# Zeros and noise in attention, w1b ahead of W2, and split indirect additions

## The edit

The zeros are written in four DMAs between the copies of attention's last batch, in place of two after it, and in a layout in which each partition writes consecutive rows. The noise is loaded to a tile of its own in that batch. All w1b matrices are loaded before W2. Each indirect addition becomes two, of 256 columns each, on a view of the output with half rows; the two halves have a semaphore each, and follow only their own predecessor. Row tables carry two indices for that. The spreading of G goes to three queues (6, 5 and 5 DMAs) in place of two (8 and 8), with GpSimd's part after its first two gathers. The first tile's products start on the first half of W2's chunks when that half is split. Declarations, the row tables' widths and semaphore counts that follow from this are left out here.

```diff
         Gs = at(10, 0, SLOT).bitcast(F16).rearrange("p (j e n) -> p j e n", j=4, e=E)
+        SPREAD = [[(0, 0), (0, 1), (0, 2), (0, 3), (2, 0), (2, 1)], [(1, 0), (1, 1), (1, 2), (1, 3), (3, 0)],
+                  [(2, 2), (2, 3), (3, 1), (3, 2), (3, 3)]]
+        def spread_g(r, j):
+            return (Gs[r * Q:(r + 1) * Q, j].rearrange("p e n -> p (e n)"),
+                    G16[j * Q:(j + 1) * Q, r % 2].rearrange("p e n -> p (e n)"))
...
                     load_early(b, m)
+                if last and m == 1:
+                    sp.dma_start(noise_sb, noise.rearrange("(t p) e -> p t e", p=P)).then_inc(noise_loaded, 16)
...
             sp.wait_ge(scores_done, PAIRS)
-            sp.dma_start(noise_sb, noise.rearrange("(t p) e -> p t e", p=P)).then_inc(noise_loaded, 16)
             load_a(6)
...
-            for e in range(E - 1):
+            for e in range(E):
                 load_b(e)
             sp.wait_ge(perm_ready, 1)
             used_a(9)
             load_w2(0)
-            load_b(E - 1)
             sp.wait_ge(listed, 1)
...
             sp.wait_ge(ghi_ready, E)
-            for r in (0, 2):
-                for j in range(4):
-                    sp.dma_start(Gs[r * Q:(r + 1) * Q, j].rearrange("p e n -> p (e n)"),
-                                 G16[j * Q:(j + 1) * Q, 0].rearrange("p e n -> p (e n)")).then_inc(gs_loaded, 16)
+            for r, j in SPREAD[0]:
+                sp.dma_start(*spread_g(r, j)).then_inc(gs_loaded, 16)
             sp.wait_ge(w2_loaded[1], 16)
...
                 if k == E - 1:
-                    sp.wait_ge(gs_loaded, 16 * 16)
+                    sp.wait_ge(gs_loaded, 16 * 11)
+                    sp.wait_ge(gs_spread, 16 * 5)
                 for n in range(4):
-                    sp.wait_ge(added, 16 * (6 * (k - 2) + n + 1))
+                    sp.wait_ge(added[1], 16 * (6 * (k - 2) + n + 1))
                     own = slice(n * (FT // 4), (n + 1) * (FT // 4))
...
+            def zero_out(n):
+                flat = out.rearrange("(p i) (h n) -> p (i h) n", p=P, h=2)
+                own = slice(n * flat.shape[1] // 4, (n + 1) * flat.shape[1] // 4)
+                pool.dma_start(flat[:, own], zeros[:, :].unsqueeze(1).to_broadcast(
+                    [P, own.stop - own.start, 256])).then_inc(out_zeroed, 16)
             reorder(0, 0)
             reorder(0, 1)
             nc.gpsimd.memset(zeros[:, :], 0.0).then_inc(dz, 1)
             nc.gpsimd.memset(trow[:, :], 0.0).then_inc(dz, 1)
             pool.wait_ge(dz, 3)
-            nc.gpsimd.iota(trow[:, ROW - 1:ROW].bitcast(I32), [[0, 1]], base=N, channel_multiplier=1
+            nc.gpsimd.iota(trow[:, ROW - 2:ROW].bitcast(I32), [[1, 2]], base=2 * N, channel_multiplier=2
                            ).then_inc(const_ready, 1)
...
                     spread_memv(*((b, m - 2) if m >= 2 else (b - 1, m + PPB - 2)), b * PPB + m + 1)
+                    if b == B - 1 and m >= 1:
+                        zero_out(m - 1)
             spread_memv(B - 1, PPB - 2, PAIRS)
+            zero_out(3)
             spread_memv(B - 1, PPB - 1, PAIRS)
-            pool.wait_ge(scores_done, PAIRS)
-            rows = out.shape[0] // P
-            for h in range(2):
-                pool.dma_start(out.rearrange("(i p) n -> p i n", p=P)[:, :, h * 256:(h + 1) * 256],
-                               zeros[:, :].unsqueeze(1).to_broadcast([P, rows, 256])).then_inc(out_zeroed, 16)
             pool.wait_ge(const_ready, 2)
...
-                if i:
-                    pool.wait_ge(added, i * 16)
                 pool.wait_ge(y2_scaled, i + 1)
-                pool.indirect_dma_start(
-                    out=out, out_offset=bass.IndirectOffsetOnAxis(ap=tab[:, i, ROW - 1:ROW].bitcast(I32), axis=0),
-                    in_=ysb[i % RING], in_offset=None, compute_op=ALU.add).then_inc(added, 16)
+                for h in range(2):
+                    if i:
+                        pool.wait_ge(added[h], i * 16)
+                    pool.indirect_dma_start(
+                        out=out.rearrange("r (h c) -> (r h) c", h=2),
+                        out_offset=bass.IndirectOffsetOnAxis(
+                            ap=tab[:, i, ROW - 2 + h:ROW - 1 + h].bitcast(I32), axis=0),
+                        in_=ysb[i % RING][:, h * (DM // 2):(h + 1) * (DM // 2)], in_offset=None,
+                        compute_op=ALU.add).then_inc(added[h], 16)
             AHEAD = 8
             pool.wait_ge(spare_stored, 16)
             pool.wait_ge(rows_stored, 16)
             pool.wait_ge(slot_row_ready, 1)
-            for i in range(AHEAD):
+            gather(0)
+            gather(1)
+            pool.wait_ge(ghi_ready, E)
+            pool.wait_ge(glo_ready, E)
+            for r, j in SPREAD[2]:
+                pool.dma_start(*spread_g(r, j)).then_inc(gs_spread, 16)
+            for i in range(2, AHEAD):
                 gather(i)
-            pool.wait_ge(out_zeroed, 32)
+            pool.wait_ge(out_zeroed, 64)
             for i in range(TILES):
                 add(i)
                 if i + AHEAD < TILES:
                     gather(i + AHEAD)
-            pool.wait_ge(added, 16 * TILES)
+            for h in range(2):
+                pool.wait_ge(added[h], 16 * TILES)
...
-            def tile(i, par, last=False, early=False):
+            def tile(i, par, last=False, early=False, first=False):
                 expert = place_of(i)
                 if not last:
                     spread(i + 1, 1 - par)
                     following = expert_of(i + 1)
                 if not early:
                     pe.wait_ge(y2_scaled, i - 1)
-                pe.wait_ge(w2_ready, expert + 1)
+                if first:
+                    pe.wait_ge(w2_half, 1)
+                else:
+                    pe.wait_ge(w2_ready, expert + 1)
                 pe.wait_ge(relu_act, 2 * i + 1)
                 down(i, par, expert, ((0, 0), (0, 1)), range(4))
+                if first:
+                    pe.wait_ge(w2_ready, 1)
                 pe.wait_ge(relu_act, 2 * i + 2)
...
             pe.wait_ge(te_ready, 1)
-            pe.wait_ge(gs_loaded, 16 * 16)
+            pe.wait_ge(gs_loaded, 16 * 11)
+            pe.wait_ge(gs_spread, 16 * 5)
             spread(0, 0)
             hidden(0, 0, expert_of(0))
-            tile(0, 0, early=True)
+            tile(0, 0, early=True, first=True)
             tile(1, 1, early=True)
...
                 if not early:
-                    act.wait_ge(added, (i - RING + 1) * 16)
+                    for h in range(2):
+                        act.wait_ge(added[h], (i - RING + 1) * 16)
                 act.wait_ge(y2_done, i + 1)
...
             act.wait_ge(glo_ready, E)
-            for r in (1, 3):
-                for j in range(4):
-                    act.dma_start(Gs[r * Q:(r + 1) * Q, j].rearrange("p e n -> p (e n)"),
-                                  G16[j * Q:(j + 1) * Q, 1].rearrange("p e n -> p (e n)")).then_inc(gs_loaded, 16)
+            for r, j in SPREAD[1]:
+                act.dma_start(*spread_g(r, j)).then_inc(gs_loaded, 16)
...
                     last.then_inc(w2_ready, 1)
+                elif k == 0:
+                    last.then_inc(w2_half, 1)
```

More of the change, by code:

```diff
@@ L38, in attention_moe_moe @@
     TILES = 2 * N // P + E - 1
-    ROW = NS + 2
+    ROW = NS + 3
     SCALE = float(D) ** -0.5
@@ L76, in attention_moe_moe @@
         pid = sb("pid", [P, 2])
+        noise_in = sb("noise_in", [P, NT * E])
         ps = ctx.enter_context(nc.psum_tensor("ps", [P, 8, 512], F32))
@@ L140, in attention_moe_moe @@
         nl, tmp, oh0 = [grid(lflat, i) for i in range(3)]
-        noise_sb = grid(at(11, SLOT - 256, RT), 0)
+        noise_sb = grid(noise_in, 0)
         noise_q, nl_q, tmp_q = [x.rearrange("p (j n t) e -> p n t j e", j=4, n=2) for x in (noise_sb, nl, tmp)]
@@ L251, in attention_moe_moe @@
         w2_ready = sem("w2_ready")
+        w2_half = sem("w2_half")
         w2_peak = sem("w2_peak")
@@ L270, in attention_moe_moe @@
         gs_loaded = sem("gs_loaded")
+        gs_spread = sem("gs_spread")
         kw_zeroed = sem("kw_zeroed")
@@ L328, in attention_moe_moe @@
         y2_scaled = sem("y2_scaled")
-        added = sem("added")
+        added = [sem(f"added{h}") for h in range(2)]
         noise_loaded = sem("noise_loaded")
@@ L593, in _ @@
             for kk in range(2):
-                nc.gpsimd.iota(crow[:, :, kk, ROW - 1].bitcast(I32), [[P, NT]], base=0, channel_multiplier=1
-                               ).then_inc(const_ready, 1)
+                nc.gpsimd.iota(crow[:, :, kk, ROW - 2:ROW].bitcast(I32), [[2 * P, NT], [1, 2]], base=0,
+                               channel_multiplier=2).then_inc(const_ready, 1)
             pool.wait_ge(const_ready, 9)
@@ L1416, in _ @@
                 link(V.tensor_reduce(posf.rearrange("p (t k) -> p t k", k=2)[:, :, kk], tmp, AX, ALU.add))
-            dve.wait_ge(out_zeroed, 32)
+            dve.wait_ge(out_zeroed, 64)
```

## What the kernel has to compute

```python
# per chunk of 32 queries: 8 memory keys and a window of 56 keys
a = softmax(scale * q_c @ k_full.T); out[:, :, c_start:c_end] = a @ v_full
...
logits = x @ phi                       # soft mixture: 32 slots
d = softmax over tokens; slot_input = d.T @ x
slot_out[e] = relu(slot_input[e] @ w1[e]) @ w2[e]
x = softmax over slots(logits) @ slot_out
...
logits = x @ w_gate                    # top-2 mixture
noisy_logits = logits + log1p(exp(x @ w_noise)) * noise
top2 = the two largest; top2_w = softmax(their logits)
out = zeros
for e, k: out[mask] += top2_w[mask, k] * (relu(x[mask] @ w1[e]) @ w2[e])
```

## Baseline

| | us |
|---|---|
| median of 3 runs | 652.79 (649.62 to 653.08) |
| profiled execution, own time | 652.11 |
| its span in the profile | 650.0 |
| attention's last product ends | about 162 |
| last DMA wait of the soft mixture ends (L812) | 234.98 |
| last DMA wait of `first_layer` ends (L875) | 290.80 |
| first product with W2 (L931) | 317.34 |
| last addition issued (L615) | 639.19 |
| issue to landing of the zeros, 3,200 KB each, 2 DMAs | 17.8 |
| issue to landing of an addition | 4.7 to 5.1 |
| from one tile's products to the next, in most of the loop | 5.68 |

### Profiler output for the unedited kernel

The page is one execution under the profiler, slowest core; times in us unless marked ns, Lnnn a source line. Parts: engine busy times, 40 slices in busy tenths (PEclk is TensorE's granted clock), DMA queues, the critical chain, the costliest instruction groups (busy, mean ns, idle before and its releaser), DMA issues.

```text
span 650.0 us, 15639 instructions
## 1 busy us (share of the span) xinstructions
PE 552.1 (85%) x5340; PEld 341.5 (53%) x5341; DVE 346.0 (53%) x593; ACT 259.2 (40%) x559; POOL 241.2 (37%) x203
## 2 busy tenths in 40 slices
PE   4889999998787566641599999999999999999992
PEld 3789889997354243330254454545455445544440
DVE  5367787775621016847666655666555666321220
ACT  2577788873210002202134443434434344433440
POOL 2465545546000000012145454544455445544221
PEclk9789999997798777775599999999999999999996
DMA  5689999632999999995245564545464553333332
GB/s 142 209 223 249 267 270 261 169 93 64 332 340 400 395 400 408 404 367 129 44 99 117 84 147 84 133 76 124 84 143 81 123 101 52 52 50 39 45 48 32
DMA packets 92635, 111.81 MB, mean 172 GB/s; under 512 B 33216, under 2 KB 58720, under 8 KB 92592
## 3 DMA queue, kind: packets, MB, share of 16 engines
q1 hardware_dynamic: 80624, 87.27, 41.8%
q0 software_dynamic: 11584, 22.89, 21.3%
q10 hardware_dynamic: 384, 1.05, 0.8%
HBM read 87.27 MB, written 21.82 MB: 168 GB/s over the span
## 4 chain that ended last, share of the span: by engine, by line
PE 71%; DMA 14%; SPq 6%; DVE 4%; issue 2%; ACT 1%; POOL 0%; DVEq 0%; ACTq 0%; POOLq 0%
PE ps L931 44%; DMA arena<-in_moe_w_dram 13%; SPq L422 5%; PE ps L656 4%; PE ps L922 4%; PE ps L668 4%; PE ps L701 4%; PE ps L672 4%; PE ps L731 3%; PE ps L712 2%; PE ps L687 2%; PE ps L875 1%; DMA out_dram<-comb,arena 1%; DVE arena L1510 1%; DVE stat L1480 1%
## 5 line engine op out<-in xcount | busy, mean ns | idle before, releaser
L931 PE MATMUL ps<-arena 128*128 x1320 | 301.1, 382 | 4.0 <-issue 2.7
L931 PEld LDWEIGHTS ps<-arena 128*128 128x128 f16 x1320 | 126.1, 98 | 144.1 <-issue 12.2
L1545 DVE SCALAR_TENSOR_TENSOR arena<-ps,arena 128x1024 f16<-128x1024 f32 x55 | 67.3, 1224 | 143.6 <-ACT arena L1121 143.6
L1121 ACT ACTIVATE arena<-ps 128x512 f16<-128x512 f32 x110 | 59.7, 594 | 138.3 <-PE ps L922 138.3
L615 POOL DMA_INDIRECT out_dram<-arena x27 | 49.6, 1838 | 75.4 <-ACT arena L1133 40.7
L606 POOL DMA_INDIRECT arena<-slot_rows,zeros x55 | 56.6, 1029 | 54.7 <-DMA arena<-slot_rows,zeros 21.9
L615 POOL DMA_INDIRECT out_dram<-logits,arena x14 | 26.8, 1913 | 51.5 <-ACT logits L1133 34.2
L615 POOL DMA_INDIRECT out_dram<-comb,arena x14 | 24.0, 1717 | 36.8 <-DMA out_dram<-logits,arena 20.3
L1510 DVE SCALAR_TENSOR_TENSOR arena<-arena,stat 128x2048 f16<-128x2048 f32 x16 | 37.4, 2342 | 0.0
L1130 ACT ACTIVATE small<-arena,stat 128x1 f32 (+1 forms) x55 | 16.2, 294 | 51.9 <-PE ps L931 43.9
L922 PEld LDWEIGHTS ps<-small,arena 128*128 x440 | 29.5, 98 | 13.8 <-issue 1.0
(11 more groups left out here) (242 smaller groups left out, 765.4 us busy)
## 6 DMA issues: line engine op xcount, KB each, us to landing
arena<-in_moe_w_dram SPq DMA_DIRECT2D x20, 2048.0 KB, 21.0
arena<-in_moe_w_dram SPq DMA_DIRECT2D x12, 1024.0 KB, 6.9
arena<-in_moe_w_dram SPq DMA_DIRECT2D x24, 512.0 KB, 3.3
out_dram<-zeros POOLq DMA_DIRECT2D x2, 3200.0 KB, 17.8
arena<-in_q_dram SPq DMA_DIRECT2D x16, 384.0 KB, 4.7
arena<-in_k_dram SPq DMA_DIRECT2D x16, 384.0 KB, 5.4
arena<-in_v_dram SPq DMA_DIRECT2D x32, 176.0 KB
arena<-arena SPq DMA_DIRECT2D x8, 128.0 KB
```

What stands on the lines that cost most here:

```text
L931: last = mm(psY[par], hT[par][:, ph, c, :], W2[:, bass.ds(expert, 1), pw, c, :].rearrange("p o n -> p (o n)"), start=(c == 0 and ph == 0 a ...
L1121: nc.scalar.activation(hT[par][:, 0, 4 * n:4 * n + 4, :].rearrange("p c n -> p (c n)"), psH[par][:, n, :], ACT.Relu).then_inc(relu_act, 1)
L1545: V.scalar_tensor_tensor(out=hT[i % 2][:, 1].rearrange("p c n -> p (c n)"), in0=psH[i % 2].rearrange("p a n -> p (a n)"), scalar=0.0, in1= ...
```

## Measured

Change in run time: -3.9%.

The changed kernel took 627.31 us (median of 4 runs, 623.15 to 628.61), the kernel before 652.5 us beside it: a ratio of 0.961, 95% interval 0.957 to 0.966, so 25.2 us less. The profiled execution was the fastest of the changed kernel's, 623.15 us with a span of 621.0, 29.0 less than the span of before.

A forecast was written before the change was run, and what follows sets the result against it. Attention, the weight-bound middle, where transfers set the pace, and the 55-tile loop, where TensorE is never idle, were taken to matter. 652.8 - 27 before the loop + 2 for attention - 1 at the end gave 627 us, range 617 to 640.

The forecast's parts named there:

- Soft mixture, forecast 18 us less: After attention, the first layer and its logits should end about 18 us earlier, with zeros and noise moved.
- The zeros, forecast at 16.5 from their bytes: In the weight-bound middle: 6.55 MB written during attention instead, at 398 GB/s, saves 16.5 us.
- The noise, forecast at 2: In the weight-bound middle: moving its load too saves a further 2 us, suggested by 327 GB/s while both ran.
- The order of the weights: In the middle: loading w1b's last matrix before W2 removes a second wait, about 7 us less.
- the first half of W2: Before the loop: releasing half of W2 saves one of two rests, 4.61 / 2 = 2.3 us.
- the list and the reductions of the other experts follow without a gap: On VectorE before the loop: w1b's last matrix arrives in time, so no wait remains; about 7 us.
- Attention, charged 2 us: Attention takes the zeros while the last q and k come in, GpSimd issuing between copies: 2 us more, an estimate.
- TensorE is never idle, so faster additions buy almost nothing: In the 55-tile loop, 5.68 us a tile: TensorE sets the pace, so split additions gain almost nothing there.
- The tail, forecast 1 us less for faster additions: At the kernel's end: faster additions save perhaps 1 us.
- The way to a slower kernel: In the loop: two issues plus waits make GpSimd need 6.2 us a tile, 29 us more, about 656; slower 0.05.

## Afterwards

### Why the prediction was right, and where it was not

The time was forecast at 627 us and measured at 627.3. The main cause is the one named: the zeros and the noise no longer share the transfer engines with the expert weights. In the profiles the soft mixture shrank from 77.0 to 57.1 us. With these two moves alone, made to the kernel before, it shrank to 56.8, and the kernel took 641.4 us against 651.0 beside it (ratio 0.982, 0.977 to 0.987), 10 to 12 us less, since attention gave part of the 20 us back; the rest of the 25 us came from the other parts. But the sum was right partly because misses cancelled.

- Soft mixture, forecast 18 us less: 20.0. The zeros, forecast at 16.5 from their bytes, were worth 14.8 when they alone were put back. The noise, forecast at 2, was worth nothing when it alone was put back (56.9 against 57.1 us). Beside the zeros it was worth more: with the zeros alone put back after attention the stage took 5.2 us less than in the kernel before, which has both there. There the two queues took turns piece by piece, 808 pieces of 4,096 bytes of zeros to 824 of 32 bytes of noise in 10 us; the noise landed after 20.8 us in place of 3.7, and the weights queued behind it waited for the end of the zeros. Separate terms were added for two transfers that act together. The 5.2 us are a difference of two kernels, not of one edit. The Trainium skill's page "DMA: Bandwidth & Descriptors" (section "Why small descriptors are slow (HBM only)") says that each packet and each descriptor carries a fixed overhead, which weighs most on small ones. The traces don't show this as the cause: a piece of noise took about 9 ns with the zeros beside it and without; what held it was the wait for its turn behind a long piece.
- The order of the weights and the first half of W2, forecast 7 and 2.3 us less: from the list to G's last maximum 13.5 us became 8.4, which is 5.2 less, and the next stage gave 1.5. The step that failed is "the list and the reductions of the other experts follow without a gap": they do, but the list itself came 2.9 us later after the logits. With the soft mixture shorter, the list waits for a w1b matrix that precedes its products on TensorE (VectorE idle 10.55 us). With the old order put back in the changed kernel, 3.0 us came back. The half was sized rightly: with the first tile waiting for the whole of W2 again, the first product came 2.5 us later. It started at 295.75 us, on the spreading of G, which landed at 292.2; the half was ready at 295.2.
- Attention, charged 2 us: mis-sized. From GpSimd's copy of the third last q to the end of attention took 49.7 and 50.2 us without zeros, and 52.6 to 59.5, median 56.7, in the eight profiles with a DMA of zeros after each of the last pairs: near 7 us, the changed kernel's own profile with the smallest. Put together behind the last q and k they cost more still (61.8 us, the last v waited 11.2). There the zeros' pieces of 4,096 bytes took turns with v's of 256, 813 to 806 in 10 us, and v came at 21 GB/s, against 97 with the zeros after attention. So it is not one load's place but 6.55 MB in long pieces among loads in short ones that attention waits for; this was counted for v in that kernel alone.
- The loop, "TensorE is never idle, so faster additions buy almost nothing": the second half held, the first didn't. With one chain of whole additions the loop took 315.4 us, against 315.1 with halves. But the loop before had 14 tiles of 5.8 to 6.2 us in place of 5.68, 5.1 us in all, which the mean hid, and all but one of 5.86 are gone. Neither the split additions, the three queues, the weights' order nor the first tile's early start, each undone alone, brought them back (314.5 to 315.9 us); the kernel before with the two moves alone, and with these and one wait more for TensorE, kept them (319.3 and 318.9 us). What took them away was not found; the row tables' old width alone, and two parts undone together, were not tried. The Trainium skill's page "Runtime: NRT & Kernel Launch" (section "Instruction fetch mechanics") says that a taken branch to a page of instructions no longer held forces a fetch first, and late long tiles are every second one, as the loop's turns are; but the instruction queue moved 0.49 MB before and after alike, so the traces don't bear it out.
- The tail, forecast 1 us less for faster additions: 2.1, and these came back with one chain of whole additions (12.4 us against 10.1). But the last half landed later after the last output than a whole addition did, 6.5 us against 5.9; what shrank is GpSimd's DRAIN at the end, from 6.0 us to 3.1.
- The way to a slower kernel, GpSimd needing 6.2 us a tile, did not come: two additions at 1.56, a gather at 1.51 and three pauses of 0.30 make 5.5 us, just within 5.68. That this is the figure forecast is luck: it was 2.26 + 2.26 + 0.99, from an addition slower than most (median 1.59) and a gather of 0.99 where the mean after is 1.51, and without the pauses.

Taken with attention at its median, the stages give 7 - 20.0 + 2.9 - 5.2 - 1.5 - 5.3 - 2.1 = -24.2 us, near the 25.2 measured. Against the forecast, 8.4 us more came off (soft mixture 2.0, loop 5.3, tail 1.1) and 10.5 less (order and half together 5.5, attention 5.0). That the sum met the time so closely is luck.

### What to carry to other kernels

When a transfer is moved out of a stretch that is bound by transfers, its bytes over the rate give the gain there (16.5 us forecast for the zeros, 14.8 measured). In the new place ask which loads share the engines with it and how long their pieces are: a DMA share of 0.17 on average did not help loads in pieces of 256 bytes that ran beside pieces of 4,096. For the same reason, nothing urgent should be queued behind small pieces while another queue writes long ones. Read the time between like instructions of a loop one by one, not as a mean: 14 of 55 tiles were long, and a mean busy share of 0.99 hid 5 us. And undo parts one at a time before crediting them: what looked like the additions' gain in the loop was not theirs.

### What the runs showed of the hardware that was not expected

Two queues with work took turns piece by piece, so that the one with the smaller pieces got the smaller share of the bytes: 824 pieces of 32 bytes to 808 of 4,096, 806 of 256 to 813 of 4,096, and 406 to 394 where both had 4,096. A transfer of 96 KB in 3,072 pieces of 32 bytes landed after 3.7 us behind an otherwise free queue and after 20.8 beside the zeros, and the next two issues of its queue took 19.7 us. A DRAIN on GpSimd at the end took 5.9 to 6.0 us after indirect additions of whole rows and 3.1 to 3.3 after halves. And a loop on TensorE can lose up to 0.6 us at every second tile to its own issue, nearly the same tiles in three profiles, and next to none in eight others with the same loop on TensorE.
